# One transfer instead of two for channels that both halves of TensorE's array hold

## What was changed

The remaining channels of x (first block and later blocks) and those of the up weights were each loaded by two transfers, one per half of the partitions. Now one transfer writes all 128 partitions. Its source is a view with an outer dimension of 2 (the batch entry for x, a repeat of stride zero for the weights), then the 64 channels, then the columns. The bytes written are the same. The waits count one transfer instead of two; for the weights the count follows from the length of `piece_source`.

```diff
@@ piece_source
             if kind == "up_rem":
-                return [(w_in[P:D, a:b], slice(0, REM)), (w_in[P:D, a:b], slice(REM, P))]
+                return [(w_in[P:D, a:b].unsqueeze(0).to_broadcast([2, REM, b - a]), slice(0, P))]
@@ load_x_first
-                for t in range(B):
-                    sp.dma_start(xraw_rem[t * REM:(t + 1) * REM, HALO:], x[P:D, t, 0:T]).then_inc(x_rem_first_loaded, 16)
+                sp.dma_start(xraw_rem[:, HALO:], x[P:D, :, 0:T].rearrange("c t n -> t c n")).then_inc(x_rem_first_loaded, 16)
@@ load_x
-                for t in range(B):
-                    sp.dma_start(xraw_rem[t * REM:(t + 1) * REM, :], src[P:D, t, :]).then_inc(x_loaded, 16)
+                sp.dma_start(xraw_rem[:], src[P:D].rearrange("c t n -> t c n")).then_inc(x_loaded, 16)
@@ ScalarE
-            act.wait_ge(x_rem_first_loaded, 32)
+            act.wait_ge(x_rem_first_loaded, 16)
@@ mix_second_rem_tap0
-                dve.wait_ge(x_loaded, 48)
+                dve.wait_ge(x_loaded, 32)
@@ mix
-                        dve.wait_ge(x_loaded, 48 * blk)
+                        dve.wait_ge(x_loaded, 32 * blk)
@@ mix_first_rem
-                    dve.wait_ge(x_rem_first_loaded, 32)
+                    dve.wait_ge(x_rem_first_loaded, 16)
```

## What the kernel has to compute

```python
out = einsum('hk,bskhg->bshg', softmax(weight), windows_of_7(x))   # x: 2 x 4096 x 192, 8 heads
x = out.reshape(8192, 192)

h = x @ w_in                                   # layer 1, 192 x 2048
g = where(h >= 1, h, where(h <= -1, 0, (h + 1)**2 / 4))
x = g @ w_out                                  # 2048 x 192

h = x @ moe2_w_in                              # layer 2
g = s * maximum(h, 0)**2 + b
return g @ moe2_w_out
```

## Where the time went without the edit

| | before |
|---|---|
| median of 3 runs | 1122.0 us (1121.96 to 1122.37) |
| the profiled execution's own time | 1122.05 us |
| its span in the profile | 1119.9 us |
| PE (matmul) busy | 1114.1 us, 99% |
| PEld (weight load) busy | 916.0 us, 82% |
| DVE (VectorE) busy | 855.1 us, 76% |
| ACT (ScalarE) busy | 691.9 us, 62% |
| granted TensorE clock, mean | 1.0 |
| DMA moved | 21.30 MB, mean 19 GB/s |

### Its profile

The page is one execution under the profiler, slowest core; times in us unless marked ns, Lnnn a source line. Parts: engine busy times, 40 slices in busy tenths (PEclk is TensorE's granted clock), DMA queues, the critical chain, the costliest instruction groups (busy, mean ns, idle before and its releaser), DMA issues.

```text
span 1119.9 us, 22859 instructions
## 1 busy us (share of the span) xinstructions
PE 1114.1 (99%) x9718; PEld 916.0 (82%) x9718; DVE 855.1 (76%) x773; ACT 691.9 (62%) x691; POOL 12.7 (1%) x29
## 2 busy tenths in 40 slices
PE   9999999999999999999999999999999999999998
PEld 6888888888888888888888888888888888888887
DVE  8999878776787778867778777787767877766655
ACT  7878755576655665566654666556656566665554
POOL 4000000000000000000000000000000000000000
PEclk9999999999999999999999999999999999999999
DMA  5022100100000000010000100001000000000000
GB/s 168 22 67 67 30 1 1 30 30 1 1 1 30 29 1 1 1 34 25 1 1 2 57 1 1 1 27 32 1 1 1 1 29 1 1 1 1 29 1 29
DMA packets 13044, 21.30 MB, mean 19 GB/s; under 512 B 1184, under 2 KB 5792, under 8 KB 12960
## 3 DMA queue, kind: packets, MB, share of 16 engines
q1 hardware_dynamic: 12880, 19.99, 5.9%
q0 software_dynamic: 64, 0.00, 0.0%
q10 hardware_dynamic: 16, 0.00, 0.0%
HBM read 13.70 MB, written 6.29 MB: 18 GB/s over the span
## 4 chain that ended last, share of the span: by engine, by line
PE 99%; DVE 1%; ACT 0%; issue 0%; ACTq 0%
PE h L913 31%; PE acc L1006 31%; PE acc_rem L1017 20%; PE h L926 15%; DVE mixed L725 0%; DVE mixed_rem L735 0%; PE acc L1035 0%; PE acc_rem L1038 0%; ACT L538 0%; PE acc L960 0%; PE acc L1096 0%; PE acc_rem L1096 0%; DVE x_lo L836 0%; PE h L1143 0%; ACTq L536 0%
## 5 line engine op out<-in xcount | busy, mean ns | idle before, releaser
L633 DVE SCALAR_TENSOR_TENSOR g<-r,per_row,h 128x1024 f32<-128x1024 f32 x128 | 161.9, 1278 | 94.2 <-ACT r L416 94.2
L439 ACT ACTIVATE g_hi<-g,per_row 128x1024 fp32r<-128x1024 f32 x127 | 146.4, 1153 | 114.3 <-PE acc_rem L1017 105.0
L413 ACT ACTIVATE r<-h,per_row 128x1024 f32<-128x1024 f32 x126 | 136.1, 1113 | 113.5 <-PE h L926 113.1
L416 ACT ACTIVATE r<-h 128x1024 f32<-128x1024 f32 x128 | 127.4, 1025 | 127.0 <-PE h L926 123.5
L913 PE MATMUL h<-x_rem,up_rem_hi 64*128 64x512 f32 x1016 | 197.8, 386 | 0.0
L1006 PE MATMUL acc<-g_lo,dn_hi 64*128 64x512 f32 x1012 | 197.0, 386 | 0.0
L1006 PE MATMUL acc<-g_hi,dn_hi 64*128 64x512 f32 x1012 | 197.0, 386 | 0.0
L1006 PE MATMUL acc<-g_hi,dn_lo 64*128 64x512 f32 x1012 | 197.0, 386 | 0.0
L1017 PE MATMUL acc_rem<-g_hi,dn_rem 64*128 64x512 f32 x1012 | 197.0, 386 | 0.0
L1017 PE MATMUL acc_rem<-g_lo,dn_rem 64*128 64x512 f32 x1012 | 197.0, 386 | 0.0
L657 DVE SCALAR_TENSOR_TENSOR g_lo<-g,per_row,g_hi 128x1024 fp32r<-128x1024 f32 x127 | 162.7, 1281 | 35.0 <-ACT g_hi L439 34.9
(11 more groups left out here) (184 smaller groups left out, 1377.4 us busy)
## 6 DMA issues: line engine op xcount, KB each, us to landing
xraw<-in_x SPq DMA_DIRECT2D x7, 518.0 KB, 4.3
out<-res SPq DMA_DIRECT2D x7, 512.0 KB, 3.2
stage<-in_moe_w_out SPq DMA_DIRECT2D x6, 384.0 KB, 3.4
xraw_rem<-in_x SPq DMA_DIRECT2D x14, 129.5 KB, 4.0
out<-shared SPq DMA_DIRECT2D x7, 256.0 KB, 3.4
stage<-in_moe_w_in SPq DMA_DIRECT2D x6, 256.0 KB, 4.7
stage<-in_moe_w_in SPq DMA_DIRECT2D x2, 512.0 KB, 5.1
xraw<-in_x SPq DMA_DIRECT2D x2, 256.0 KB, 2.8
```

Of the source, the lines that this page charges most:

```text
L413: nc.scalar.activation(r[k][:], h[k][:], ACT.Relu, scale=0.5, bias=half[:, 0:1]).then_inc(r_ready if two else relu_done[k], 1)
L416: nc.scalar.activation(r[k][:], h[k][:], ACT.Relu).then_inc(r_ready, 1)
L439: nc.scalar.activation(dst[:], g[k][:], ACT.Identity, bias=shift[:, 0:1]).then_inc(hi_ready, 1)
L633: nc.vector.scalar_tensor_tensor(g[k][:], r[k][:], scale[:, 0:1], h[k][:], ALU.mult, ALU.mult).then_inc(h_used, 1)
```

## Expected

TensorE was taken to set the time, busy 1114.1 of 1119.9 us. Late loads of +9 to +12, +2 to +5 and +2 to +5 us were summed to +17 us, giving 1139 us, range 1126 to 1153.

## Measured

The kernel now needs 1.2% more time.

| | before | after |
|---|---|---|
| median | 1122.03 us (1121.96 to 1122.37, 4 runs) | 1135.17 us (1134.85 to 1135.54, 4 runs) |
| ratio to before, 95% interval | | 1.0117 [1.0105, 1.013] |
| span of the profiled execution | 1119.9 us | 1132.8 us |
| PE busy | 1114.1 us | 1118.7 us |
| DVE / ACT busy | 855.1 / 691.9 us | 855.4 / 692.1 us |

The account below looks back on a forecast made before the run.

Parts of the forecast that it names:

- The cause: Merged transfers are dealt out by their outer dimension of two entries, so two of the 16 DMA engines carry everything.
- The rate: Each DMA engine moves 18.9 GB/s, so on two engines 256 KB take 6.9 us and 512 KB 13.9 us.
- The opening: First block: 472 KB per engine delay the third weight pair's cast and the first ReLU behind it, +9 to +12 us.
- Layer 1's last pair: The 512 KB pair following x of block 1 lands 7 + 14 us after its issue, +2 to +5 us.
- Layer 2's pairs: Second layer's pairs take 13.9 us but are due two chunks, 8.7 us, after their issue, +2 to +5 us.
- the saved issues: SyncE's queue loses one issue of about 0.6 us per pair; first matmuls wait for VectorE's mixing, worth 0 to 0.5 us.
- The later loads of x: x loads of later blocks have over 100 us of slack, so no loss was forecast for them.

## Review

### Why the prediction was right

The prediction was 1139 us within 1126 to 1153 us, and 1135.2 us was measured, 13.1 us over the kernel before. The cause and the two places of the loss were forecast. The closeness of the point is partly luck: of its three terms one was 2.6 us too large, one 3.5 us too large and one 2 us too small, and the step that gave the last one rested on two errors against each other. (A pair here is the load of one piece of the up weights' 64 remaining rows, which both halves of the partitions get.)

**The cause.** The merged transfer's source has an outer dimension of 2, and such a transfer is carried by two of the 16 DMA engines, so that its data lands after ScalarE wants it. The prediction assumed this, with no row behind it; now it is measured. In the changed kernel's trace the DMA share is 0.12 to 0.13, two sixteenths, at 49 to 53 GB/s, while a merged transfer runs. With nothing merged, but each half of 64 rows cut into 62 and 2 rows, the kernel took 1136.2 us; cut into 60 and 4 rows it took 1122.3 us; cut into 61 and 3 rows, 1185.8 us. With one transfer whose source is 128 plain rows it took 1122.4 us. The Trainium skill ("DMA: Bandwidth & Descriptors", "Why a DMA increments its semaphore by 16 and not by 1") states that the number of engines is the largest up to 16 that divides the sizes of the slowest dimensions of both sides. By that rule an outer 2 beside 128 partitions gives 2 engines, 62 rows give 2, 60 give 15 and 61 give 1, and the traces agree where they show a share: 0.12 to 0.13 with the outer 2, 0.13 at 50 GB/s with 62 rows and 0.06 to 0.07 at 25 to 27 GB/s with 61. No stretch of the run with 60 rows singles out 15 engines.

**The rate was mis-sized.** The term was 18.9 GB/s per engine, from bytes over busy share on the page before. The engines gave about 26 GB/s (53 GB/s on two). The average is taken over stretches in which nearly all 16 engines work at once, and there each is slower: in the kernel before, from 8 to 10 us, they moved 291 GB/s at a share of 0.91, which is 20 GB/s per busy engine. Why each is slower then was not tried. By the higher rate a 512 KB pair takes about 10 us of transfer (layer 2's second one landed 12.2 us after its issue) and not 13.9 us.

**The opening: +9 to +12 us forecast, +7.9 us found.** The prediction added up what lies on each of the two engines up to layer 1's third weight pair, 472 KB, and had this pair land 25.6 us later, at about 28 us; its cast, at 14.96 us before, stands ahead of the first ReLU in ScalarE's order. It landed at 23.8 us, and the first ReLU started at 24.75 us instead of 16.81 us, 7.9 us later. The 472 KB at 26 GB/s would take 18.6 us, to about 21 us; where the other 3 us went was not tried by itself. The prediction also named 22.18 us as the time at which TensorE takes the first rounded g. By the chain before it is 21.50 us, the first of two such steps, which changes nothing in the sum. Two things were not seen. One is a second chain of the same length: x and the first two pairs hold the first rounded x until 17.1 us instead of 11.0 us, and with the third pair alone taken back to two transfers the kernel still took 1135.0 us. The other is the clock: after its 5 us of standing still TensorE did the first matmuls of that run at half clock, one every 0.43 us instead of every 0.23 us. In the changed kernel the first matmuls after 5.4 us of waiting also start every 0.43 us.

**Layer 1's last pair: +2 to +5 us forecast, nothing found.** The prediction had this 512 KB pair land 7 + 14 us after its issue, the 7 us behind x of block 1 on the same two engines. It was issued at 29.26 us and cast at 44.43 us, 15.2 us later, with no wait for it, and TensorE has no wait between 34 and 110 us. The step that failed is this sum. The x in front of it had been issued at 20.01 us, 9.3 us earlier, so most of its 7 us had passed; the pair's own 13.9 us, counted from its issue as the prediction did, end before the cast even at the assumed rate. At 26 GB/s the full sum, 5 + 10 us, does so too, by a little.

**Layer 2's pairs: +2 to +5 us forecast, 5.5 us found.** Merged alone they cost 5.5 us. The prediction had each pair take 13.9 us and be due two chunks, 8.7 us, after its issue, so 5.2 us late. In the changed kernel the second pair landed 12.2 us after its issue, and ScalarE was ready for it 5.5 us after it (5.4 us in the kernel before), so it was 6.7 us late. The rate was too low and the due time too late, and the two errors nearly cancel. ScalarE waited these 6.7 us and TensorE 2.7 us. The rest appears as slow matmuls (granted clock 0.66 and 0.50 from 120 to 124 us). But with layer 2's pairs alone merged (1127.5 us), 22 matmuls on zero weights ahead of the stop kept the clock at 1.00 and left the time at 1128.0 us: TensorE then waited 1.0 us for VectorE's g instead. The reading that ScalarE and VectorE, with work to catch up, set the pace there fits this wait; it was not tried by itself. With the splitting of the weights moved to later chunks, the second pair cast 13.7 us after its issue, the same slow loads cost nothing (1122.2 us).

**Terms that held.** The prediction gave 0 to 0.5 us for the saved issues. They are worth nothing (1122.4 us with all of them saved and 16 engines at work), since the start waits for VectorE's mixing. The later loads of x cost nothing, as forecast: TensorE waits for nothing after 122 us. The whole is 7.4 us for x and layer 1 merged together and 5.5 us for layer 2: 12.9 of 13.1 us. The point was 4 us too high: 2.6 us for the opening, mostly the rate, and 3.5 us for layer 1's last pair, less 2 us for layer 2.

### What to carry to other kernels

Before merging transfers, look at the outermost dimension of both sides: a view with 2 entries in front of 64 rows, or a row count like 62, puts all bytes on two engines. Here 512 KB then took 12.2 us from issue to landing, where its two halves of 256 KB took 3.8 us each in the kernel before (layer 2's second pair). Then ask for each load when its data is wanted: the slow loads cost nothing where the schedule had slack (x of the later blocks, layer 2 with later casts) and the whole delay where engines that work in order stood behind them. A DMA share that sits at 0.12 or 0.06 while something waits for a load is the sign in the profile.

### What the runs showed of the hardware that was not expected

The queue that issues the transfers is held up too when several transfers lie on few engines. In the changed kernel single issues on SyncE's queue, about 0.6 us each before, took up to 4.0 us, also those of transfers over all engines. This is the source view of the issuing line (duration min/median/max in ns):

```profile
L284 SPq DMA_DIRECT2D stage<-in_moe_w_in x7: 341/533/3992, 3.7 to 106.2; - x7
L284 SPq DMA_DIRECT2D stage<-in_moe_w_out x6: 367/380/3074, 8.4 to 128.5; - x6
```

The down weights' issue of 3.07 us starts at 8.35 us, while x's remaining channels are still on their way, so transfers queued behind start later than their own bytes explain. It is the engines and not the number of transfers: with each half cut into 62 and 2 rows the five issues for the first 256 columns took 4.1 us, and into 60 and 4 rows, as many issues, 1.9 us. With layer 2's pairs alone merged no issue of weights took longer than 0.65 us. That a full queue of the two busy engines blocks the issue is an inference, and what the delay costs was not tried by itself.

TensorE's clock fell in some stops and in others only after work had begun again. In the changed kernel's opening TensorE did nothing from 12.5 to 17.8 us, and the granted clock was 1.00 up to 14.5 us, 0.81 in the next half microsecond and 0.50 from 15 us on. Around layer 2's second pair it stood still from 118.1 to 120.5 us, with a granted clock of 1.00 up to 120.5 us, then 0.62 for half a microsecond and 0.50. With layer 2's pairs alone merged, a stop of 2.6 us ended at 113.04 us, the next matmuls ran at full speed but for one more wait of 0.7 us, and their starts went from every 0.23 us to every 0.43 us only at 115.65 us.
